# Small expert items on VectorE: the low parts of weight chunks and hidden chunks in turns, gate at the item's end

### What does this kernel compute?

```python
for e in range(E):                     # E = 8, D = 384, F = 1024, N = 3072 tokens
    mask = expert_idx == e
    if not mask.any():
        continue
    h = np.maximum(x[mask] @ w1[e], 0.0)
    out[mask] = gate_w[mask, None] * (h @ w2[e])
```

### What was edited?

In the small item VectorE makes the low part of weight chunk f and then that of hidden chunk f, for f from 0 to 7. Before, the weight chunks ran AHEAD = 4 chunks in front of the hidden ones. The three register loads, the wait for `acc_ready` and the copy of the gate into `gate_now` stand behind this loop instead of ahead of it. ScalarE's order is the same as before, with the weight chunks four ahead.

```diff
@@ -1558,17 +1558,15 @@
 
             def rest_item(k):
                 j = NT + k
+                for f in range(KE):
+                    split_w2(j, f)
+                    hidden_low(j, f, P)
                 ex = dve.value_load(rest_e[0:1, bass.ds(k + 1, 1)], min_val=0, max_val=E - 1)
                 g = dve.value_load(rest_gate[0:1, bass.ds(k + 1, 1)], min_val=0, max_val=NB)
                 b = dve.value_load(rest_block[0:1, bass.ds(k + 1, 1)], min_val=0, max_val=NB - 1)
                 dve.wait_ge(e["acc_ready"], SUB * (NT + 1) + k)
                 nc.vector.tensor_copy(gate_now[:, 0:1], coef[:, bass.ds(g, 1), bass.ds(ex, 1)].rearrange("p n a -> p (n a)")
                                       ).then_inc(e["gate_ready"], 1)
-                for f in range(KE + AHEAD):
-                    if f < KE:
-                        split_w2(j, f)
-                    if f >= AHEAD:
-                        hidden_low(j, f - AHEAD, P)
                 dve.wait_ge(e["down_mm"], KE * (j + 2) + RING)
                 dve.wait_ge(e["stored"], 16 * (j + 1))
                 dve.wait_ge(e["gate_ready"], j + 1)
```

### What does the profiler show before the change?

The page is one execution under the profiler, slowest core; times in us unless marked ns, Lnnn a source line. Parts: engine busy times, 40 slices in busy tenths (PEclk is TensorE's granted clock), DMA queues, the critical chain, the costliest instruction groups (busy, mean ns, idle before and its releaser), DMA issues.

```text
span 1038.9 us, 26555 instructions
## 1 busy us (share of the span) xinstructions
PE 984.9 (95%) x10935; PEld 852.4 (82%) x10935; DVE 563.9 (54%) x1080; ACT 482.0 (46%) x991; POOL 323.7 (31%) x292
## 2 busy tenths in 40 slices
PE   4799999999999967999999999999999999999997
PEld 3699999999999855887887878878878799898996
DVE  3577777776766736634344343343446456556524
ACT  2566676666666525433343343333425344343423
POOL 4655655565566410002020020100201823122302
PEclk9699999999999997999999999999999999999999
DMA  7323322333330007101010010100105332553141
GB/s 150 68 61 83 70 62 64 83 84 84 83 70 12 18 25 243 61 6 56 1 61 0 0 61 0 60 0 0 61 1 182 122 106 78 183 182 121 67 156 46
DMA packets 132747, 74.61 MB, mean 72 GB/s; under 512 B 78712, under 2 KB 124160, under 8 KB 132640
## 3 DMA queue, kind: packets, MB, share of 16 engines
q1 hardware_dynamic: 130240, 68.35, 23.4%
q10 hardware_dynamic: 2400, 4.72, 1.2%
HBM read 58.70 MB, written 14.35 MB: 70 GB/s over the span
## 4 chain that ended last, share of the span: by engine, by line
PE 57%; ACT 2%; DVE 2%; issue 1%; DMA 1%; ACTq 0%; SPq 0%; DVEq 0%
PE m_out L1614 29%; PE m_hid L1614 26%; ACT m_x_f L1259 1%; DVE m_act_r L1486 1%; PE m_out L1636 1%; DMA m_raw<-in_moe_w_in_dram 1%; PE m_out L1646 0%; DVE m_early_weights L1507 0%; DVE m_g_lo L1489 0%; ACT m_g_hi L1242 0%; ACT m_act_r L1239 0%; ACT m_early_weights L1278 0%; ACTq L1261 0%; DVE m_early_weights L1354 0%; ACT m_early_weights L1216 0%
## 5 line engine op out<-in xcount | busy, mean ns | idle before, releaser
L1486 DVE SCALAR_TENSOR_TENSOR m_act_r<-m_act_r,m_sb_col 128x512 f32<-128x512 f32 x96 | 81.0, 844 | 137.1 <-ACT m_act_r L1239 136.9
L1188 POOL TENSOR_TENSOR m_early_weights<-m_raw,m_early_weights 128x384 fp32r<-128x384 f32 x56 | 61.3, 1100 | 200.8 <-ACT m_early_weights L1275 200.2
L1174 POOL TENSOR_TENSOR m_sq<-m_x_f 128x512 f32<-128x512 f32 x18 | 20.1, 1132 | 324.5 <-ACT m_x_f L1259 323.7
L1239 ACT ACTIVATE m_act_r<-m_hid 128x512 f32<-128x512 f32 x96 | 57.1, 595 | 134.3 <-PE m_hid L1614 134.2
L1242 ACT ACTIVATE m_g_hi<-m_act_r,m_sb_col 128x512 fp32r<-128x512 f32 x96 | 69.6, 725 | 103.1 <-DVE m_act_r L1486 103.1
L1489 DVE SCALAR_TENSOR_TENSOR m_g_lo<-m_act_r,m_sb_col,m_g_hi 128x512 fp32r<-128x512 f32 x96 | 72.2, 752 | 76.1 <-ACT m_g_hi L1242 76.1
L1614 PE MATMUL m_hid<-m_x_hi,m_early_weights 128*128 128x512 f32 x288 | 98.1, 402 | 15.2 <-DVE m_x_lo L1360 15.2
L1614 PE MATMUL m_out<-m_early_weights,m_g_hi 128*128 128x384 f32 x400 | 103.9, 341 | 4.1 <-DVE m_g_lo L1512 4.1
L583 DVE TENSOR_TENSOR a_resid_b<-a_vb,a_solve 128x384 bf16<-128x384 f32 x144 | 78.2, 552 | 54.4 <-PE a_solve L810 31.9
L1614 PE MATMUL m_hid<-m_ex_hi,m_early_weights 128*128 128x512 f32 (+1 forms) x336 | 105.6, 378 | 0.0
L1614 PE MATMUL m_out<-m_g_hi,m_early_weights 128*128 128x512 f32 x288 | 97.1, 391 | 1.1 <-DVE m_g_lo L1489 1.1
(11 more groups left out here) (222 smaller groups left out, 2385.0 us busy)
## 6 DMA issues: line engine op xcount, KB each, us to landing
m_raw<-in_moe_w_dram SPq DMA_DIRECT2D x56, 384.0 KB, 6.6
a_b_rows<-in_beta_dram SPq DMA_DIRECT2D x48, 128.0 KB, 3.2
a_k_raw<-in_k_dram SPq DMA_DIRECT2D x24, 192.0 KB, 3.1
a_q_raw<-in_q_dram SPq DMA_DIRECT2D x48, 96.0 KB, 2.7
a_v_raw<-in_v_dram SPq DMA_DIRECT2D x24, 192.0 KB, 3.7
xT_scratch<-a_y_T SPq DMA_DIRECT2D x48, 96.0 KB, 2.1
m_x_raw<-xT_scratch SPq DMA_DIRECT2D x6, 768.0 KB, 4.3
x2T_scratch<-m_x_f ACTq DMA_DIRECT2D x6, 768.0 KB, 3.5
```

The source lines that it names most:

```text
L1174: nc.gpsimd.tensor_tensor(sq[:, min(k, 1), :], x2_f[:, k, :], x2_f[:, k, :], ALU.mult).then_inc(s["x2_sq"], 1)
L1188: nc.gpsimd.tensor_tensor(w1_part(1, f), w1_raw[:, :, c], f32(w1_part(0, f)), ALU.subtract).then_inc(e["w1_lo_ready"], 1)
L1239: nc.scalar.activation(act_r[:, f % RING, :], hid[f % RING][:, :], ACT.Relu).then_inc(s["relu_ready"], 1)
L1486: nc.vector.scalar_tensor_tensor(out=rr, in0=rr, scalar=sb_col[:, 0:1], in1=rr, op0=ALU.mult, op1=ALU.mult).then_inc(s["sq_ready"], 1)
```

### What were the times without the change?

| | |
|---|---|
| time, median of 3 runs | 1042.12 us (1041.02 to 1043.02) |
| the profiled execution: its time | 1041.14 us |
| its span in the trace | 1038.9 us |
| TensorE busy | 984.9 us (95%) |
| VectorE busy | 563.9 us (54%) |
| ScalarE busy | 482.0 us (46%) |
| GpSimd busy | 323.7 us (31%) |

### What was expected?

Where the change acts, it took TensorE waiting for VectorE as the bound. 3.4 us (earlier start) + 1.3 us (clock) - 0.2 us (end) = 4.5 us off 1042.12 us: 1037.6 us, range 1036.3 to 1039.9 us.

### Did it help?

New time over old: 0.9943, so faster.

| | before | changed |
|---|---|---|
| time, median of 6 runs each | 1042.16 us (1040.99 to 1043.21) | 1036.38 us (1034.35 to 1037.66) |
| ratio | | 0.9943, 95% interval [0.9928, 0.9959]: 5.9 us, 4.3 to 7.5 us |
| the profiled execution: time, span | 1041.14, 1038.9 us | 1034.35, 1032.1 us |
| from the start of the last large item's sum to the end of the span | 22.0 us | 18.0 us |
| TensorE busy | 984.9 us | 979.3 us |

The last row but one is the stretch that the change can reach: the sum of the last large item starts at 1016.92 us before and at 1014.09 us after, and behind it comes only the small item. Of the 6.8 us between the two spans, 4.0 us lie in this stretch and 2.8 us ahead of it, where both kernels run the same instructions.

A forecast was written before the change was run, and what follows sets the result against it.

The forecast's parts named there:

- first second-layer matmul earlier: Small item's start: TensorE's first second-layer matmul begins at 1020.8 us instead of 1024.25 us, 3.4 us gained.
- clock kept up: Step behind TensorE's stop: with a stop under 1 us, full clock instead of 0.53, 1.3 us more gained.
- later steps: Later pairs in the small item: about 0.9 us of VectorE against 1.6 us of TensorE a step, adding nothing.
- gate and loads at the end: Before the final sum: about 1.1 us needed, VectorE idle for 1.26 us there, so 0.2 us charged.
- Start of the item: VectorE before the first matmul: 0.5 of 1.1 us saved; first weight part at 1019.7 us, done at 1020.4 us.
- The strongest way to end slower: Five weight parts (0.74 us each) on TensorE's path, gate 1.1 us, clock falling: about 1043.5 us; slower given 0.03.
- The rest of the kernel put at nothing: Ahead of the small item: the forecast sum, 4.5 us off 1042.12 us, has no term for it.

### Why was the prediction right in direction and mechanism, and where its sizes failed?

**Main cause.** The small item's first second-layer matmul waited 4.14 us for VectorE, which made five weight parts (low parts of chunks of w2) ahead of the first hidden part (low part of a hidden chunk) although the matmul needs one of each. In turns the wait is 0.41 us and TensorE's clock no longer falls: 4.0 us less from the start of the last large item's sum to the end. With the turns alone, the gate left ahead of the loop, the kernel took 1038.06 us against 1041.68 us before; with the gate moved alone it took 1042.22 us. The turns are the cause.

The prediction was 4.5 us off 1042.12 us, so 1037.6 us, in a range of 1036.3 to 1039.9 us. Two of its steps failed: it put the gate and its register loads at the item's end at 0.2 us, and it put everything ahead of the small item at nothing.

The terms, counted in the last stretch of the two traces (from the start of the last large item's sum to the end, 22.0 us before and 18.0 us after). A step is the first layer of one hidden chunk and the second layer of the chunk two before it:

| term | forecast | measured |
|---|---|---|
| first second-layer matmul earlier | 3.4 us | 3.74 us (7.33 to 3.59 us into the stretch) |
| clock kept up | 1.3 us | 1.48 us (first step 3.04 to 1.69 us, second 1.72 to 1.59 us) |
| later steps | 0 | 0 (6.51 us in both) |
| gate and loads at the end | -0.2 us | -1.29 us (last matmul to final sum 0.33, now 1.62 us) |
| rest of the stretch | 0 | 0.04 us |
| sum | 4.5 us | 4.0 us |

**Start of the item: nearly right, by two errors that offset in part.** Of the 1.1 us between the large item's sum and the first weight part the prediction left about 0.6 us for loading the item count and entering the loop. They cost nothing: VectorE's sequencer does them at 1014.5 to 1014.9 us, while the large item's four sums are still running until 1016.3 us, and the first weight part starts as the last sum ends. Against that it priced a weight part at 0.74 us, the mean of five, but that mean mixes two sizes: 1.15 us while GpSimd makes its own weight parts, 0.54 us when GpSimd is done.

**The clock: right, and shown.** In the order of before the granted clock was 0.53 of full speed from 1024 to 1027 us, behind the stop of 4.14 us, so nearly all of it at 1.2 GHz, the lower of the two levels, and the step there took 1.9 times the 1.59 us of later ones. With 16 extra matmuls in this stop and all else as before, the step behind it took 1.70 us instead of 3.04 us and the last stretch 20.5 us instead of 22.0 us. A stop of 0.41 us, and one of 1.47 us with the turns alone, left the clock at 1.00. These are single traces (two for 0.41 us), and a stop of 2.56 us elsewhere in the kernel lowered the clock in five of seven, so how often each stop costs the clock is not shown. The Trainium skill, TensorE: Matmul & The Clock Gate, in Part 1 on the clock gate, gives an idle state of 1.2 GHz and a busy one of 2.4 GHz; the nearly doubled step agrees.

**The end of the item: the term that was mis-sized.** The prediction said that VectorE had 1.26 us idle ahead of the final sum, that gate and loads need 1.1 us, and charged 0.2 us. The 1.1 us were only what had been visible of them before: moved to the end, the same loads and copy took 2.27 us. So about half of their time must have run under the large item's sums, which is worked out from these two numbers and not seen in a row. At the item's end they can't start before the last hidden part, which ends at 1026.5 us, and TensorE's last matmul, at 1027.5 us, covers only 0.9 us of them. The three loads took 2.0 us of VectorE's sequencer, 0.66 us each, and 2.12 us passed without work on VectorE before the gate copy. With loads and gate spread over pairs in which VectorE waited for ScalarE anyway, the final sum again came 0.33 us behind the last matmul and the last stretch fell from 18.0 to 16.8 us.

**The strongest way to end slower** had weight parts, each behind a hidden part that waits for TensorE, land on TensorE's path. It did not happen: from the sixth chunk on VectorE waited 0.84 us for ScalarE in front of each hidden part, and the steps stayed at 1.59 us.

**The rest of the kernel put at nothing: the step that set the time below the range.** The median was 1036.38 us against a low end of 1036.3 us; the ratio puts it at 1042.12 x 0.9943 = 1036.2 us, a hair under it. The small item doesn't account for this: it gave 4.0 us, and 5.9 us were measured. In the pair of traces 2.8 us lie ahead of the last stretch, in instructions that the change doesn't touch. There TensorE's clock fell behind the router's stop of 2.56 us in the trace of before and not in that of the changed kernel (1.6 us), and another 1.25 us arose between the start and the router, where the mean granted clock of the first 100 us was 0.91 before and 0.95 changed; how much of that part is the clock was not worked out. With the changed kernel run again the clock fell at the router too, the last large item's sum began at 1017.57 us instead of 1014.09 us, and the gain was 4.5 us (3.0 to 5.9 us).

So the forecast sum of 4.5 us came near by luck. The end of the item was priced 1.1 us too low, the start and the clock together 0.5 us too low as gains, and with the end alone priced rightly the sum would have been 3.4 us. The range needed room for the 2 to 5 us by which the runs of one kernel differ, not for another mechanism. The first median lies in a gap between two groups of the changed kernel's times, where no run was; the median of all its twelve runs is 1037.54 us against 1041.69 us for 23 runs of the kernel before, 4.15 us. That the surplus of 1.9 us is chance is borne out by this, not proved: 4.0 us lie just outside the first interval and inside the second, and whether the two groups are the two ways at the router is not shown, since single times come without traces.

### What carries over to other kernels?

Where one engine prepares two operands for another, make the first pair first, and run ahead only with what it can do while it waits; look for the wait in front of the consumer's first instruction. A pipeline's fill can cost twice, as here, where TensorE's clock fell behind a stop of 4.14 us, so price the steps behind the stop too. A register load that shows as a short gap need not be cheap: before moving one, find out what it ran under, and put it where its engine waits for another anyway. And where a change gains a few us in a thousand, give the range room for the difference between runs of one kernel, and read the stretch that the change touches by itself.

### What did the runs show of the hardware that was not expected?

- Three register loads from SBUF on VectorE took 2.0 us, 0.66 us each, and VectorE did nothing meanwhile. Behind four queued sums of 2.19 us the same loads, with the loop's entry, left a gap of 0.95 us; with the loads spread over the pairs, the one behind the fourth pair left none.
- The weight part (two inputs from SBUF) took 1.15 us beside GpSimd's work and 0.54 us without; the hidden part (one input from PSUM, one from SBUF) took 0.28 us either way. These are the first pair and the fourth of the changed kernel. DMA traffic is not the reason: from 1016 to 1017 us, within the first weight part, the DMA engines moved nothing. The Trainium skill, GPSIMD Engine Reference, section Specifications, says that GpSimd shares its SBUF interfaces with VectorE and contends with its instructions that have two SBUF inputs; the trace agrees.
- Behind one and the same idle time of 2.56 us, at 815 us, TensorE's clock stayed up in two of the seven traces (six matmuls in 1.06 us, and the pair behind them in 0.62 us), fell during the six matmuls in four (1.74 to 1.93 us), and right behind them in one (the pair took 1.00 us). The Trainium skill, TensorE: Matmul & The Clock Gate, Part 1, says that the number of slow matmuls at a kernel's start varies from run to run of one kernel; the two traces of the changed kernel, 1.06 and 1.93 us, show the same kind of variation in mid-kernel.
